# Another order of TensorE's products in the periods of attention with expert groups

### What is the reference?

```python
# q, k, v: (4, 8, 576, 64)
scores = scale * np.matmul(q, k.transpose(0, 1, 3, 2))
scores = np.where(block_i >= block_j, scores, -1e9)      # blocks of 64 positions
scores = scores - np.max(scores, axis=-1, keepdims=True)
attn = np.exp(scores)
attn = attn / (np.sum(attn, axis=-1, keepdims=True) + 1e-09)
x = np.matmul(attn, v)                                   # to (2304, 512)
...
h = np.maximum(np.maximum(x @ w1, x @ w2), x @ w3)       # 512 to 768
x = h @ w_out
...
h = x @ w_in                                             # 512 to 2048
out = (h * np.cos(h)) @ w_out2
```

### What does the change do?

On TensorE, in the full periods, `vB` goes behind `s0`, `vC` goes in front of `x1`, and `x3` goes behind `G3`, in front of `m`. `vA` and `vB` exchange their parts, so that `vA` ends with 320 columns and `vB` with 128. Step `x2` takes its two products in the opposite order (256 columns, then 192), written to the same places as before. The lists of VectorE and ScalarE for the full periods are reordered to go with it. The exchange of parts and the order in `x2` hold in the bare periods too.

```diff
+LONG_FIRST = ("2",)
...
-VALUES = {"A": (3, 0), "B": (4, 1), "C": (2,), "D": (5, 6)}
+VALUES = {"A": (4, 1), "B": (3, 0), "C": (2,), "D": (5, 6)}
...
 PE_PERIOD = {
...
-    "full": ["vA", "s1", "vB", "s0", "x1", "x2", "vC", "vD", "G1", "x3", "s4", "G3", "x4", "m", "G2"],
+    "full": ["vA", "s1", "s0", "vB", "vC", "x1", "x2", "vD", "G1", "s4", "G3", "x3", "m", "x4", "G2"],
...
 DVE_PERIOD = {
...
-    "full": ["s0", "inv", "norm1", "norm0", "x1", "s1", "norm_low", "G1", "x2", "s4", "x3", "G3", "W1", "G2",
+    "full": ["s1", "s0", "inv", "norm1", "norm0", "x1", "norm_low", "x2", "G1", "s4", "G3", "x3", "W1", "G2",
              "x4", "W2"],
...
 ACT_PERIOD = {
...
-    "full": ["W1", "x1", "x2", "norm_high", "take", "G1", "x3", "split", "G3", "m", "x4", "W2", "G2"],
+    "full": ["x1", "x2", "norm_high", "take", "G1", "W1", "split", "G3", "x3", "m", "x4", "W2", "G2"],
...
-                at = 0
+                if s in LONG_FIRST:
+                    runs.reverse()
                 for j, q0, m in runs:
+                    at = min(PT_AT[i] for i in range(p0, p1) if PARTS[i][0] == j) - PT_AT[p0]
...
-                    at += m
```

### What does the profiler show before the change?

How to read it: one execution, slowest core, us unless ns; L and a number is a source line. 1 busy time by engine, 2 the same in 40 slices (tenths; PEclk the granted TensorE clock), 3 DMA queues, 4 the chain that set the end, 5 groups by cost and what they waited for, 6 DMA issues and landing times.

```text
span 908.4 us, 15461 instructions
## 1 busy us (share of the span) xinstructions
PE 888.8 (98%) x5657; PEld 828.3 (91%) x5657; DVE 502.2 (55%) x1009; ACT 501.7 (55%) x997; POOL 204.3 (22%) x198
## 2 busy tenths in 40 slices
PE   8987999999999999999999999999999999999998
PEld 6765999999999999999999999999999899999997
DVE  4466874544545535431213688576576576576565
ACT  4555754554545445421332788566666566566665
POOL 8654552434333434210543000000000000000000
PEclk9999999999999999999999999999999999999999
DMA  5866423333233232102410600200200200200001
GB/s 128 209 167 169 138 61 80 73 79 81 54 84 75 67 93 55 54 25 78 137 61 15 233 1 1 70 1 1 69 0 0 69 0 0 69 0 0 35 1 36
DMA packets 53221, 58.31 MB, mean 64 GB/s; under 512 B 26161, under 2 KB 36890, under 8 KB 53162
## 3 DMA queue, kind: packets, MB, share of 16 engines
q1 hardware_dynamic: 52874, 57.32, 22.7%
q10 hardware_dynamic: 288, 0.20, 0.1%
HBM read 38.34 MB, written 9.51 MB: 53 GB/s over the span
## 4 chain that ended last, share of the span: by engine, by line
PE 92%; DVE 3%; DMA 2%; ACT 1%; issue 1%; SPq 1%; POOL 0%; POOLq 0%; DVEq 0%; ACTq 0%
PE M_ps L707 8%; PE M_ps L709 8%; PE M_ps L708 8%; PE S_ps L800 5%; PE S_ps L799 5%; PE S_ps L798 5%; PE O_ps L772 4%; PE O_ps L770 4%; PE O_ps L771 4%; PE M_ps L772 4%; PE M_ps L770 4%; PE M_ps L771 4%; PE M_ps L717 3%; PE M_ps L719 3%; PE M_ps L718 3%; PE S_ps L609 3%
## 5 line engine op out<-in xcount | busy, mean ns | idle before, releaser
L707 PE MATMUL M_ps<-x,w_h 128*128 128x288 f32 x576 | 171.2, 297 | 1.2 <-DVE x L862 1.2
L709 PE MATMUL M_ps<-x,w_h 128*128 128x288 f32 x576 | 169.6, 294 | 0.0
L708 PE MATMUL M_ps<-x,w_l 128*128 128x288 f32 x576 | 169.5, 294 | 0.0
L707 PEld LDWEIGHTS M_ps<-x,w_h 128*128 128x128 f32 x576 | 108.1, 188 | 3.0 <-DVE x L862 1.4
L834 DVE TENSOR_REDUCE neg_max<-S_ps 128x1 fp32r<-128x192 f32 (+4 forms) x160 | 71.1, 483 | 69.9 <-PE S_ps L609 69.8
L708 PEld LDWEIGHTS M_ps<-x,w_l 128*128 128x128 f32 x576 | 108.2, 188 | 0.1
L709 PEld LDWEIGHTS M_ps<-x,w_h 128*128 128x128 f32 x576 | 108.1, 188 | 0.0
L1138 ACT ACTIVATE away<-rest 128x384 f32<-128x384 f32 x96 | 50.5, 526 | 99.0 <-DVE rest L943 99.0
L1244 POOL TENSOR_TENSOR h_l<-h_f,h_h 128x288 fp32r<-128x288 f32 x48 | 39.7, 827 | 221.3 <-ACT h_h L1071 221.3
L873 DVE TENSOR_TENSOR m_tmp<-M_ps,m_tmp 128x288 f32<-128x288 f32 x48 | 21.9, 457 | 118.2 <-PE M_ps L709 118.1
L1053 ACT ACTIVATE pt_h<-T_ps 128x448 fp32r<-128x448 f32 (+1 forms) x88 | 44.2, 502 | 75.0 <-PE T_ps L657 74.5
(11 more groups left out here) (125 smaller groups left out, 2280.1 us busy)
## 6 DMA issues: line engine op xcount, KB each, us to landing
qk_hl<-qk_hm SPq DMA_DIRECT2D x64, 144.0 KB, 2.5
qk_raw<-qT SPq DMA_DIRECT2D x32, 144.0 KB, 3.1
qk_raw<-kT SPq DMA_DIRECT2D x32, 144.0 KB, 3.3
w_raw<-w SPq DMA_DIRECT2D x12, 384.0 KB, 4.7
inv_b<-inv_d SPq DMA_DIRECT2D x16, 288.0 KB, 3.7
y_d<-y_out SPq DMA_DIRECT2D x32, 144.0 KB, 1.8
y_raw<-y_d SPq DMA_DIRECT2D x6, 768.0 KB, 4.8
out<-o_out SPq DMA_DIRECT2D x17, 256.0 KB, 2.1
```

What stands on the lines that cost most here:

```text
L707: mm(o, w_h, x_h, start=k == 0, stop=False)
L708: mm(o, w_l, x_h, start=False, stop=False)
L709: last = mm(o, w_h, x_l, start=False, stop=k == KM - 1)
```

### How fast was the old version?

| | before |
|---|---|
| median of 3 runs | 913.57 us |
| profiled execution, its own time | 910.18 us |
| its span | 908.4 us |
| PE busy | 888.8 us, 98% |
| PE weight load busy | 828.3 us, 91% |
| VectorE, ScalarE busy | 502.2 and 501.7 us, 55% each |
| GpSimd busy | 204.3 us, 22% |
| granted TensorE clock | 0.998 |
| chain that ended last | PE 92%, DVE 3%, DMA 2% |

### Did it help?

The edit hardly moved the run time (+0.3%).

The changed kernel takes 917.09 us (median of 14 executions), the kernel before 914.97 us beside it (14 executions); the ratio is 1.003, 95% interval 1.0015 to 1.0044. It is slower by 0.3%, where 910.0 us was forecast.

The account below looks back on a forecast made before the run. TensorE was taken to bound the periods with expert groups; moved products saving 0.165 us in each of about 22 periods gave 3.6 us, or 0.4%. Forecast 910.0 us, likely between 908.0 and 913.3.

Parts of the forecast that it names:

- What bounds the kernel: Periods with expert groups, read from 190 to 520 us: TensorE sets the time, waiting only 1.8 us before expert products.
- The sum of what TensorE saves: Moved products per period: vA's 128 saves 0.045, s0's 64 0.05, x3's 64 0.07; 0.165 us over about 22 periods, 3.6 us.
- Turning x2 round: Order of x2's two products: saves about 0.02 us a period, which vC's last 192 columns in front of x1 lose again.
- What sets the loss: Products shorter than the weight load behind them: 0.045 us lost behind 128 columns, 0.07 behind 64, 0.02 before 65-column weights.
- The way to the other side: VectorE empties G1's first group only behind x2's lower half: 0.5 us stalls in some 12 periods, 916 us instead of 910.

### Why was the prediction wrong?

The change made the kernel 0.3% slower (ratio 1.003, 1.0015 to 1.0044; 917.1 us), where 910.0 us, a gain of 3.6 us or 0.4%, was forecast. The main cause is the move of x3 behind G3. x3 stands in VectorE's list ahead of the splits of the expert weights, so in period 12 VectorE waited 1.83 us for it with splits ready behind it. The last of them ended 5.1 us behind the end of that period, where before it was 1.3 us, and VectorE came into period 13 late. With that move alone on the kernel before, the time rose by 0.54% (917.4 us); with x3 put back in the changed kernel it was 911.8 us (ratio to before 0.9983, 0.9963 to 1.0003), and with the splits set ahead of x3 in VectorE's list 913.8 us, level with the kernel before.

- **What bounds the kernel: the step that failed.** The prediction said that TensorE waits for nobody in the periods with expert groups, and read this from 190 to 520 us, where PE waited 1.8 us. That wait is unchanged. What failed is the reach of the reading: the periods with expert groups have their products from 83 to 425 us, and in those up to period 13 VectorE and ScalarE also split the expert weights. The sum had no term for what the reordered lists of these two engines do there. From 93 to 145 us the changed kernel waits 3.5 us for a bank and 2.2 us for the low part of x4, and the kernel before for neither. Periods 13 and 14 together became 6.4 us longer, 1.7 us of it by a lowered clock behind the 3.5 us wait.
- **The sum of what TensorE saves.** A product of 64 or 128 columns in front of 128-column weights was to lose 0.045 to 0.07 us, and the new places were to save 0.165 us a period. With G1 put ahead of x2 and the splits ahead of x3 in VectorE's list (910.3 us, ratio to before 0.9973), periods 15 to 31 were shorter than before by 0.13 to 0.20 us each, 0.164 us in the mean. So the mechanism and the size for one period were right. At the places themselves, the four products of s1 and s0 now follow vA without any loss (0.48 us for 1,024 columns), and m follows x3's 64 columns in the 0.07 us that it wants. That kernel saved 2.8 us in periods 12 to 34 and not the 3.6 of the forecast, which counted 22 periods: 12 to 14 gave nothing together, since 13 stayed 0.6 us longer, and 32 to 34 gave nothing either. Turning x2 round, put at 0.02 us a period, gave less: with it and the exchange of parts alone, periods 15 to 31 were shorter by 0.14 us in all.
- **What sets the loss.** From the ends of the products in the trace of before, 160 to 400 us, each product taken at its columns at 2.4 GHz plus 0.012 us: 64 columns in front of 128-column weights lose 0.086 us (31 places), 128 columns 0.050 us (31), 192 columns 0.023 us (47), and 64 columns in front of 65-column weights 0.024 us (34). So a product of 64, 128 or 192 columns takes 0.115 to 0.124 us in front of 128-column weights, and one of 64 columns takes 0.063 us in front of 65-column weights. The Trainium skill, "TensorE: Matmul & The Clock Gate", section "LDWEIGHTS (loading the stationary operand)", gives a load as its columns over 1.2, in nanoseconds, so 107 and 54. The trace agrees with it within 0.02 us, though the records of the loads themselves read 188 and 136 ns.
- **The way to the other side.** The prediction named VectorE emptying G1's bank behind the lower half of x2, at 0.5 us in each of 12 periods, 6 us in all, which would have given 916 us. It is real and smaller: with G1 put ahead of x2 alone, period 13 fell by 0.55 us, periods 14, 21 and 29 by about 0.33, and periods 12 to 34 by 2.2 us, but the time stayed at 916.6 us. That its 916 us lies near the measured 917.1 is chance: the first cause was not named. The changed lists on the old products cost 1.0 us in period 13, and not by the order at G1 alone, since the splits ended 1.8 us later there too (3.1 us behind the end of period 12).
- **The first cause's size.** The delay of 1.83 us grew on its way, since the late splits fell beside GpSimd's operations: 0.68 us each became 0.68, 1.28 and 1.92. Holding GpSimd's split of q back until they were done brought the last to 0.68 us again and period 13 down by 2.0 us, but x1 waited 2.0 us for q in place of 0.5, a wait of 2.5 us for the low part of x4 stayed in period 14, and the kernel took 918.3 us.
- **The clock.** It gives an estimated 0.4 us of the loss: the mean granted clock over the executions of the two kernels was 0.9936 and 0.9931. The two profiled executions, 0.998 and 0.994, would have made it look like 3.4 us.

What pays is the new order where VectorE is not late: with the old lists up to period 13, until the weights are split, and the new ones behind it the kernel took 911.8 us where before took 914.7 (ratio 0.9961, 0.9946 to 0.9976); with the two edits to VectorE's list the ratio was 0.9973 (0.9953 to 0.9992), and the two are not told apart. In the first of these period 14 was 0.2 us longer than before, beside a wait of PE for GpSimd of 0.4 us. Left open is what keeps period 13 0.6 us longer where only VectorE's list is mended.

### What carries over to other kernels?

A "waits for nobody" is worth what its stretch covers: read it in every stage in which the changed list runs, above all in the one where a second job shares the engines. When a step moves later on the busiest engine, look in the in-order lists of the others for what stands behind it, and for work that was filling that gap. A gain of 0.13 to 0.20 us in each of some twenty periods is lost to one wait of 3.5 us, so put such an order in only where the other engines have room.

### What did the runs show of the hardware?

A subtraction on VectorE that reads two SBUF tensors of 128x512 takes 0.68 us alone, and 1.28 or 1.92 us beside an operation of GpSimd, which lengthens too (1.67 us for a 64x576 split that takes 1.42 with no such subtraction beside it). The last two splits of period 12 in the changed kernel run beside these:

```profile
108.01 1.04 POOL L1246 TENSOR_TENSOR h_l<-h_f,h_h 128x288 fp32r<-128x288 f32 x1 [5.84 <-ACT h_h L1073]
109.22 1.67 POOL L1226 TENSOR_TENSOR qk_hl<-qk_raw,qk_hm 64x576 fp32r<-64x576 f32 x1 [0.17 <-POOL h_l L1246]
```

GpSimd's two end at 109.06 and 110.90 us, and the two splits of VectorE at 109.60 and 111.45, each 0.55 us behind. The Trainium skill, "SBUF — State Buffer", section "Who interferes with whom", says that a VectorE instruction with two inputs in SBUF contends with a GpSimd instruction that reads SBUF, through a pair of ports that the two share under an exclusive lock. The run with GpSimd held back agrees: the split beside nothing takes 0.68 us, the one beside `h_l` still 1.28.

TensorE's granted clock fell to its lower level, 1.2 GHz, for 3.4 us behind a wait; at half speed that is 1.7 us of work, and the one in period 35 made the period 1.5 us longer (14.71 against 13.20). In that period, the last of the 36, PE waits 1.75 us for `h_l` in both kernels. The fall followed it in the changed kernel (421.8 to 425.2 us; 118.0 to 121.4 is the one behind the 3.5 us wait) and not in the profiled execution of before (from 418 us). Over the profiled executions of all 12 kernels period 35 took 14.7 us in seven and 13.2 us in five. Of the stretches, busy times and, behind POOL's, the granted clock:

```profile
118.00:121.40 3.40, 3.40 (x17) 3.36 (x17) 0.71 (x2) 2.28 (x5) 0.00 (x0) 0.52 0.38 87
421.80:425.20 3.40, 3.40 (x16) 3.40 (x16) 0.00 (x0) 0.41 (x1) 0.00 (x0) 0.52 0.12 43
```
```profile
418.00:428.00 10.00, 10.00 (x77) 10.00 (x77) 0.00 (x0) 2.06 (x5) 0.00 (x0) 1.00 0.23 69
```

So one profiled execution can hold or lack such a fall whatever the change was, and two spans must be compared with their clocks.
